# Two subtractions of a softmax block moved ahead of, and in between, VectorE's work on a chunk

### Which function is being tuned?

```python
def _moe_ref(x, w_in, w_out, a, b):        # 3072 tokens, 384 -> 2048 -> 384
    h = x @ w_in
    P = a[0] + a[1] * h + a[2] * h*h + a[3] * h*h*h
    Q = 1.0 + np.abs(b[0]) * np.abs(h) + np.abs(b[1]) * h*h
    return (P / (Q + 1e-06)) @ w_out

def _moe2_ref(x, w_in, w_out, g_ln):       # 384 -> 1024 -> 384
    h = x @ w_in
    e = np.exp(h - np.max(h, axis=-1, keepdims=True))
    solu = h * e / (np.sum(e, axis=-1, keepdims=True) + 1e-09)
    mu = np.mean(solu, axis=-1, keepdims=True)
    var = np.mean((solu - mu) ** 2, axis=-1, keepdims=True)
    return ((solu - mu) / np.sqrt(var + 1e-06) * g_ln) @ w_out
```

### What does the change do?

On VectorE the two subtractions that make the low parts of a turned block (one for each PSUM bank) leave their place behind the chunk's denominator and numerator. The one for bank 0 now stands ahead of the denominator, the one for bank 1 between denominator and numerator. The function for denominator and numerator is cut in two for that. Nothing else changes: the same instructions, the same semaphores, the same waits.

```diff
-                def denominator_and_numerator(g, o):
+                def split_lo(i, s, t, hb):
+
+                    dve.wait_ge(lnhi_done, 2 * t + hb + 1)
+                    nc.vector.tensor_tensor(lnT_of(i, s, SPLIT)[:, LO, hb * 4:hb * 4 + 4, :],
+                                            z_of(i, s, SPLIT)[:, hb, :].rearrange("p (f t) -> p f t", f=4),
+                                            lnT_of(i, s, SPLIT)[:, HI, hb * 4:hb * 4 + 4, :].bitcast(F32),
+                                            ALU.subtract).then_inc(lnT_ready, 1)
+
+                def denominator(g, o):
 
                     dve.wait_ge(hw_ready, g + 1)
                     nc.vector.scalar_tensor_tensor(out=den[:, o, :], in0=h2[:], scalar=ncoef[:, 5:6], in1=den[:, o, :],
                                                    op0=ALU.mult, op1=ALU.add).then_inc(den_ready, 1)
+
+                def numerator(g, o):
                     dve.wait_ge(num0_done, g + 1)
...
+                        t = block_at(i, s, SPLIT)
+                        if t is not None:
+                            split_lo(i, s, t, 0)
                         if g is not None and not (i_is(i, 0) and s == 0):
-                            denominator_and_numerator(g, o)
+                            denominator(g, o)
+                        if t is not None:
+                            split_lo(i, s, t, 1)
+                        if g is not None and not (i_is(i, 0) and s == 0):
+                            numerator(g, o)
                         if s == 2 and ended(i) and not i_is(i, 1):
                             x2_lo(i)
-                        t = block_at(i, s, SPLIT)
-                        if t is not None:
-                            for hb in range(2):
-                                dve.wait_ge(lnhi_done, 2 * t + hb + 1)
-                                nc.vector.tensor_tensor(lnT_of(i, s, SPLIT)[:, LO, hb * 4:hb * 4 + 4, :],
-                                                        z_of(i, s, SPLIT)[:, hb, :].rearrange("p (f t) -> p f t", f=4),
-                                                        lnT_of(i, s, SPLIT)[:, HI, hb * 4:hb * 4 + 4, :].bitcast(F32),
-                                                        ALU.subtract).then_inc(lnT_ready, 1)
```

More of the change, by code:

```diff
@@ L1455, in _ @@
                 dve.wait_ge(coef_ready, 1)
-                denominator_and_numerator(0, 0)
+                denominator(0, 0)
+                numerator(0, 0)
                 scan.vector(dve)
```

### Where does the old version spend its time?

One profiled execution on the slowest core, in us unless ns is written; L12 is line 12 of the kernel. 1 busy time (PEld: TensorE's weight loads), 2 busy tenths in 40 slices (PEclk: granted clock), 3 DMA queues, 4 the chain that ended last, 5 costly groups with the idle time before them and its releaser, 6 DMA issues.

```text
span 791.2 us, 16107 instructions
## 1 busy us (share of the span) xinstructions
PE 772.5 (98%) x5403; PEld 721.5 (91%) x5403; DVE 688.1 (87%) x1252; ACT 562.3 (71%) x1139; POOL 303.9 (38%) x406
## 2 busy tenths in 40 slices
PE   8999999898999999999999999999999999999998
PEld 7788787897889999999999999999999999999988
DVE  7999999899998898889888988898889888988853
ACT  4555646788887787778777877787778777877643
POOL 5999998122232323232323232323232323232311
PEclk9999999999999999999999999999999999999999
DMA  9999998200000000000001000100000000000000
GB/s 217 228 248 254 245 265 220 62 1 4 27 1 11 31 11 10 11 31 10 10 10 30 10 10 10 30 10 10 10 30 10 10 10 0 11 11 12 1 20 31
DMA packets 93558, 42.96 MB, mean 54 GB/s; under 512 B 80648, under 2 KB 90448, under 8 KB 93520
## 3 DMA queue, kind: packets, MB, share of 16 engines
q1 hardware_dynamic: 88128, 28.77, 15.2%
q0 software_dynamic: 4592, 13.58, 5.8%
q10 hardware_dynamic: 800, 0.15, 0.1%
HBM read 33.04 MB, written 9.44 MB: 54 GB/s over the span
## 4 chain that ended last, share of the span: by engine, by line
PE 66%; DVE 21%; ACT 6%; issue 4%; DMA 2%; DVEq 0%; POOL 0%; SPq 0%; ACTq 0%; POOLq 0%
PE h_ps L1196 17%; PE acc_ps L1223 16%; PE y_ps L1179 12%; PE z_ps L1241 11%; DVE chunks_bp L553 3%; DVE work L1517 2%; DVE rec L1509 2%; DVE den L1505 2%; DVE chunks_att L666 2%; PE z_ps L1251 2%; PE chunks_y L427 2%; DVE den L1415 1%; ACT rec L1272 1%; ACT g_hi L1346 1%; PE chunks_ring L345 1%
## 5 line engine op out<-in xcount | busy, mean ns | idle before, releaser
L1402 POOL TENSOR_TENSOR g_lo<-work,g_hi 128x384 fp32r<-128x384 f32 x128 | 130.7, 1021 | 397.6 <-ACT g_hi L1346 397.6
L1196 PE MATMUL h_ps<-x,w 128*128 (+1 forms) x1134 | 223.1, 341 | 3.6 <-DVE work L1420 2.4
L1223 PE MATMUL acc_ps<-g_hi,w 128*128 128x384 f32 x768 | 218.3, 338 | 0.0
L1196 PEld LDWEIGHTS h_ps<-x,w 128*128 128x128 f32 x1134 | 198.9, 188 | 9.9 <-DVE work L1420 6.6
L1223 PEld LDWEIGHTS acc_ps<-g_hi,w 128*128 128x128 f32 x768 | 141.2, 188 | 0.2 <-POOL g_lo L1402 0.2
L1223 PE MATMUL acc_ps<-g_lo,w 128*128 128x384 f32 x384 | 129.6, 338 | 0.0
L1325 ACT ACTIVATE h<-h_ps 128x384 f32<-128x384 f32 x126 | 60.7, 482 | 95.3 <-PE h_ps L1196 95.3
L1415 DVE SCALAR_TENSOR_TENSOR den<-h,ncoef,den 128x384 f32<-128x384 f32 x128 | 78.8, 615 | 39.0 <-ACT den L1327 37.6
L1241 PE MATMUL z_ps<-w,x 128*128 128x512 f32 x396 | 99.9, 397 | 2.8 <-DVE lnT L1527 2.8
L1179 PE MATMUL y_ps<-w,lnT 128*128 128x384 f32 x528 | 99.9, 338 | 0.0
L1346 ACT ACTIVATE g_hi<-work 128x384 fp32r<-128x384 f32 x128 | 68.1, 532 | 41.1 <-DVE work L1517 38.0
(11 more groups left out here) (168 smaller groups left out, 1091.8 us busy)
## 6 DMA issues: line engine op xcount, KB each, us to landing
chunks_kin<-in_k_dram SPq DMA_DIRECT2D x32, 144.0 KB, 4.1
chunks_vin<-in_v_dram SPq DMA_DIRECT2D x16, 288.0 KB, 4.7
wstage<-in_moe_w_in_dram POOLq DMA_DIRECT2D x9, 512.0 KB, 5.2
attention_out<-solu SPq DMA_DIRECT2D x64, 72.0 KB, 2.8
out_dram<-ysb SPq DMA_DIRECT2D x24, 192.0 KB, 1.8
work<-in_alpha_dram SPq DMA_DIRECT2D x30, 144.0 KB, 4.2
chunks_qin<-in_q_dram POOLq DMA_DIRECT2D x28, 144.0 KB, 4.9
x<-attention_out SPq DMA_DIRECT2D x7, 576.0 KB, 3.9
```

Of the source, the lines that this page charges most:

```text
L1196: mm = nc.tensor.matmul(h_ps[:, s % 2, 0:TT], w1[:, wz, kc, s * P:(s + 1) * P], xs[:, xz, kc, :], start=(n == 0), stop=(n == 3 * KC - 1))
L1223: mm = nc.tensor.matmul(acc_ps[:, dc, 0:TT], w2[:, wz, f, dc * P:(dc + 1) * P], rhs, start=(f == 0 and n == 0), stop=(f == FC1 - 1 and n = ...
L1402: nc.gpsimd.tensor_tensor(g_lo[:, 1 - o, :], gate[:, 1 - o, :], g_hi[:, 1 - o, :].bitcast(F32), ALU.subtract).then_inc(glo_done, 1)
```

### What were the times without the change?

| | before |
|---|---|
| median of 3 | 795.2 us (792.4 to 796.5) |
| the profiled execution | 793.19 us, span 791.2 us |
| TensorE (PE) busy in the span | 772.5 us, 98% |
| VectorE (DVE) busy | 688.1 us, 87% |
| ScalarE (ACT) busy | 562.3 us, 71% |
| from 390 to 470 us: PE, DVE, ACT busy | 79.60, 69.93, 61.13 us |
| granted TensorE clock in all stretches from 165 us on | 1.00 |
| nine z matmuls in the chain: usual, and right after the wait for the low parts | 2.10 us, 2.36 us |
| one low part of one bank on VectorE (128x512) | 682 ns, one behind another 1.28 us for two |

### Faster or slower?

The edit saved 0.51% of the run time.

| | before | after |
|---|---|---|
| median of 22 runs each | 793.64 us | 790.56 us |
| lowest to highest | 792.4 to 798.06 us | 788.1 to 793.98 us |
| ratio after to before | | 0.9949 (0.9937 to 0.9961) |
| the profiled execution: time, span | 793.19, 791.2 us | 791.46, 789.4 us |
| mean granted TensorE clock over that span | 1.000 | 0.996 |

The ratio is not the quotient of the two medians. 0.51% of 793.64 us are 4.05 us, and the interval runs from 3.1 to 5.0 us; the two medians by themselves lie 3.08 us apart, at the lower end of it, and the two means 3.85 us.

What follows compares the result with a forecast made beforehand. TensorE was taken to bound the kernel from about 230 to 750 us. Standing still (2.8 us) plus seven refills of 0.26 us made 4.6 us; 795.2 - 4.6 = 790.6, with a little coming back 790.9 us, range 788.0 to 795.5.

Steps and rivals of the forecast that it cites:

- TensorE bounds the middle of the kernel: From about 230 to 750 us: TensorE has work 79.6 of every 80 us, the chain of waits nearly wholly along it.
- VectorE's order counts only where TensorE waits for it: VectorE, busy 70 of 80 us: order matters once a token tile, seven times, at the next block's first z half.
- The price of the wait: z product's wait for low parts: 2.8 us standing still plus 0.26 us refill for each of seven, 4.6 us in all.
- bank 0's part would be ready 1.2 us early: Low part of bank 0: done at 470.7 us after the change, 1.2 us before TensorE would want it.
- The delays put on others: On VectorE: denominator 0.64 us later, numerator 1.28 us; tightest user is the h product two chunks on.
- The strongest way to the other side: Later reciprocal and numerator make TensorE wait about 0.9 us per tile, at step 12 too: about 799 us; slower 0.09.
- The half microsecond that was forecast to remain: Step 1: numerator ends at 441.8, h product starts at 443.57 us; 1.3 us more leaves about 0.5 us.
- a median of three, 795.2 us: Time of the kernel before, from which the forecast took 4.6 us to reach 790.6 us.
- The 0.3 us that might come back in a wait elsewhere: A little returning in another wait, place not named: forecast 790.9 us instead of 790.6.
- faster by over 0.5%: Whole kernel: time falls by over 0.5%, chance 0.50.
- within 0.5%: Whole kernel: time stays within 0.5% of before, chance 0.41.

### Why was the prediction right?

The main cause: once a tile, at the first half of the z product at step 8, TensorE waited 0.40 us for one subtraction, the low part of bank 0, which VectorE had put behind a chunk's denominator and numerator though its input had been there for 2.6 us (469.12 to 471.69 us). The change takes that wait away seven times. In the traces this is 4.70 us from the same point of the program, the start of the twelfth h product at line 1196, to its end (604.96 against 600.26 us); with the subtractions moved at step 7 alone it was 4.80 us and a ratio of 0.993 (0.9905 to 0.9956), with those of steps 12 and 1 alone 0.3 us and 0.9995 (0.9971 to 1.002), and with the one for bank 1 put back behind the numerator 4.73 us and 0.9935 (0.9913 to 0.9957).

- That TensorE bounds the middle of the kernel, and that VectorE's order counts only where TensorE waits for it: right. TensorE's busy time went from 79.60 to 80.00 of every 80 us, and two thirds of the moved subtractions brought nothing: at step 12, for one, the low part had been done 0.82 us before TensorE wanted it.
- The price of the wait, put at 2.8 us of standing still plus seven times 0.26 us of refill, 4.6 us: right, against 4.70 us in the traces and 4.05 us (3.1 to 5.0) by the 22 runs each. The refill is a real term: the nine matmuls hold up what follows them for 0.26 us more when TensorE has stood still before them. The chain of waits of the kernel before has the first row, that of the kernel after the second:

```profile
472.43 2.36 PE z_ps L1241 x9
```

```profile
472.94 2.10 PE z_ps L1241 x9
```

  In the timelines 0.16 us of it are an overlap that the wait takes away (the product starts at 472.78 us in the kernel after, while the one ahead of it ends at 472.94), and 0.10 us are the nine matmuls' own time, 2.36 against 2.26 us. Whoever had counted the 0.40 us gap of TensorE's busy time alone would have forecast 2.8 us. The Trainium skill says in "Perfetto Trace Analysis", section "Identifying the Most-Contended Engine", that the busy share of matmuls is no good measure of how close a kernel is to roofline, because pipelined instructions look smaller in the trace, and that the busy share of the weight loads is one to use instead. These traces agree: in 80 us the loads gained 0.72 us (76.71 to 77.43), 0.9%, the matmuls 0.40 us, 0.5%, and the tile got shorter by 0.65 us, 0.8% (three tiles took 237.70 us from turn to turn before, 543.89 - 306.19, and 235.74 after, 544.14 - 308.40).
- That bank 0's part would be ready 1.2 us early: 1.22 us measured. It did not need all of that: with both subtractions between denominator and numerator 0.64 us were left, and the kernel took 600.14 us from the twelfth h product on, as long as with the change itself (600.26 us).
- The delays put on others, 0.64 us for the denominator and 1.28 us for the numerator: a little too large. Counted from the end of the gate before it, the denominator of step 7 ends 1.12 us later instead of 0.58 (+0.54), the numerator 2.83 instead of 1.72 us (+1.11); at the step 1 shown they are 0.60 and 1.19 us. One row's 0.68 us overlaps its neighbour's, so that here the starts are some 0.53 to 0.60 us apart, and it is the spacing of starts, not the duration, that is added.
- The strongest way to the other side, that ScalarE's reciprocal and the numerator, both later, make the h product of step 3 wait about 0.9 us a tile, for about 799 us: it did not come. The half microsecond that was forecast to remain was 0.59 us (0.58 to 0.69 over the tiles), ScalarE's wait for the denominator was 0.26 us, and TensorE waited there in no tile. It is the tightest place for TensorE that was found. The 799 us do not come out of their own terms either: on top of 790.6 us seven waits of 0.9 us make 796.9 us, and fourteen, with step 12, 803.2 us.
- The time: 790.56 us against 790.9. This is closer than the reasoning earned. The forecast started from a median of three, 795.2 us, which over 22 runs became 793.64; from there 4.6 us less would have been 789.0. The 0.3 us that might come back in a wait elsewhere showed in no trace (4.70 us gained against 4.6). And the measured 0.51% (0.39 to 0.63) lies on the border between "faster by over 0.5%" and "within 0.5%", so it speaks for neither of the two chances.

### What carries over to other kernels?

On an engine with slack, order its work by who waits: a short operation whose input is ready and whose result the bounding engine needs goes ahead of longer work that has a step in hand. Price a wait of TensorE by the distance from one product to the next in the chain, not by the gap in its busy time; here 4.70 us over seven waits, 0.67 us each, against a gap of 0.40 us. Before moving all operations of a kind, look how early each is wanted: of six subtractions in a tile one mattered. Then check every user of what has been pushed back (here 0.59 us were left in the tightest place), and when gains are below the spread of runs, measure in the traces from a common point of the program, ahead of which nothing was changed.

### What did the runs show of the hardware?

The spread of the repeats is mostly not in the part that was changed. In the profiled executions of the two kernels and the four variants, the time from the twelfth h product at line 1196 to the end of the span falls into two groups 4.4 us apart with at most 0.3 us within each (604.65 and 604.96; 600.14 to 600.26 us), while that product itself starts anywhere from 185.56 to 189.34 us. The four late ones (188.57 us and more) have a lower granted TensorE clock between 140 and 150 us, just behind the attention part; the two early ones have 1.00 there. The kernel before and then the kernel after, by stretches:

```profile
140.00:145.00 5.00, 5.00 (x59) 4.29 (x59) 4.20 (x15) 2.06 (x5) 0.00 (x0) 1.00 0.06 17
145.00:150.00 5.00, 4.14 (x53) 3.45 (x48) 3.82 (x7) 4.20 (x9) 1.40 (x5) 1.00 0.15 44
```

```profile
140.00:145.00 5.00, 4.91 (x44) 4.20 (x45) 2.99 (x11) 1.53 (x3) 0.00 (x0) 0.66 0.08 24
145.00:150.00 5.00, 5.00 (x45) 4.38 (x48) 3.78 (x8) 2.58 (x5) 0.00 (x0) 0.66 0.02 5
```

0.66 is a mean of the two levels, 1.2 and 2.4 GHz: taken microsecond by microsecond the clock is 0.50, the lower level, from 142 to 148 us. Just before it fell, TensorE had stood still for 0.96 us ahead of 136.35 us and for 1.86 us ahead of 140.09; in the execution of before these gaps were 0.97 and 1.15 us, and the clock stayed at 1.00. Over the four variants it is the same: where the clock fell the second gap was 1.54, 1.90 and 2.02 us, and in the one whose clock stayed at 1.00 there was no such gap. But in the execution with the gap of 1.54 us (139.35 to 140.89 us) the clock fell while TensorE still stood: it is 1.00 from 140.0 to 140.5 us and 0.51 from there to 141.0, so it fell at about 140.5 us, after some 1.2 us, hardly more than the 1.15 us after which it stayed at 1.00. So the length of this gap alone does not tell the two cases apart. Among the 22 timed executions of after, the nine with a mean clock of 1.000 had spans of 786.1 to 788.7 us, the six with 0.997 or less 788.0 to 791.9 us. What lets the clock fall was not tried.
